# An attention, routed-experts and bilinear kernel: the first expert's rows taken from PSUM, tags gathered once, the last expert's outputs by block

**Trace summary.** One profiled execution on the slowest core, in us unless ns is written; L12 is line 12 of the kernel. 1 busy time (PEld: TensorE's weight loads), 2 busy tenths in 40 slices (PEclk: granted clock), 3 DMA queues, 4 the chain that ended last, 5 costly groups with the idle time before them and its releaser, 6 DMA issues.

```text
span 622.2 us, 10348 instructions
## 1 busy us (share of the span) xinstructions
PE 560.4 (90%) x3876; PEld 496.6 (80%) x3877; DVE 368.7 (59%) x910; ACT 274.7 (44%) x571; POOL 40.5 (7%) x51
## 2 busy tenths in 40 slices
PE   0564878899999986999999999999999999999996
PEld 0232555899999984999999998888888888888886
DVE  5999999777667645888888876444422222121211
ACT  5656475712222224777877775443332121321112
POOL 1000000001111116000000000000001000110002
PEclk9867899999999988999999999899999999999999
DMA  8990035493222115566677734222001000010001
GB/s 334 397 337 1 2 152 146 133 309 83 65 62 58 41 30 171 167 241 194 217 239 240 222 123 154 76 77 76 1 1 51 1 0 1 14 39 1 0 1 51
DMA packets 42201, 70.10 MB, mean 113 GB/s; under 512 B 12976, under 2 KB 35248, under 8 KB 41456
## 3 DMA queue, kind: packets, MB, share of 16 engines
q1 hardware_dynamic: 40624, 64.80, 31.7%
q0 software_dynamic: 1536, 4.73, 2.4%
HBM read 52.97 MB, written 16.55 MB: 112 GB/s over the span
## 4 chain that ended last, share of the span: by engine, by line
PE 80%; DVE 13%; ACT 3%; DMA 2%; issue 1%; POOL 0%; SPq 0%; DVEq 0%; ACTq 0%; POOLq 0%
PE psum L1208 25%; PE psum L1181 12%; PE psum L1006 10%; PE psum L1041 10%; PE psum L815 4%; PE psum L649 4%; PE psum L789 3%; DVE region L357 3%; PE psum L819 2%; PE psum L442 2%; DVE region L362 2%; PE psum L834 2%; PE psum L690 1%; DVE region L406 1%; PE psum L945 1%
## 5 line engine op out<-in xcount | busy, mean ns | idle before, releaser
L1223 DVE TENSOR_TENSOR ga<-ga,psum 128x512 f32<-128x512 f32 x36 | 24.8, 688 | 134.1 <-PE psum L1208 134.1
L1227 ACT ACTIVATE gh<-ga 128x512 fp32r<-128x512 f32 x36 | 22.8, 632 | 82.4 <-DVE ga L1223 77.9
L265 PE MATMUL psum<-region,ident 128*128 128x384 f32 (+1 forms) x42 | 23.3, 646 | 39.4 <-ACT region L275 28.4
L1221 ACT ACTIVATE ga<-psum 128x512 f32<-128x512 f32 x36 | 21.5, 598 | 76.3 <-PE psum L1208 76.3
L1041 PE MATMUL psum<-hh,w2h 128*128 128x224 f32 x192 | 54.1, 282 | 0.0
L1006 PE MATMUL psum<-xh,w1h 128*128 128x224 f32 x192 | 52.9, 275 | 1.3 <-DVE xl L955 1.3
L1006 PE MATMUL psum<-xh,w1l 128*128 128x224 f32 x192 | 52.8, 275 | 0.8 <-issue 0.8
L1006 PE MATMUL psum<-xl,w1h 128*128 128x224 f32 x192 | 52.7, 274 | 0.0
L1041 PE MATMUL psum<-hh,w2l 128*128 128x224 f32 x192 | 52.6, 274 | 0.0
L1041 PE MATMUL psum<-hl,w2h 128*128 128x224 f32 x192 | 52.5, 273 | 0.0
L265 PEld LDWEIGHTS psum<-region,ident 128*128 128x128 f32 x42 | 10.3, 262 | 48.6 <-issue 21.0
(11 more groups left out here) (185 smaller groups left out, 1475.3 us busy)
## 6 DMA issues: line engine op xcount, KB each, us to landing
raw<-w SPq DMA_DIRECT2D x14, 1536.0 KB, 6.9
sorted_x<-region SPq DMA_DIRECT2D x8, 579.0 KB, 11.2
queries<-qk SPq DMA_DIRECT2D x4, 1152.0 KB, 17.4
xrow<-sorted_x SPq DMA_DIRECT2D x7, 579.0 KB, 3.9
region<-x_rows SPq DMA_DIRECT2D x14, 288.0 KB
queries<-w SPq DMA_DIRECT2D x2, 1536.0 KB, 10.8
x_rows<-region SPq DMA_DIRECT2D x5, 576.0 KB, 2.8
region<-a SPq DMA_DIRECT2D x2, 1152.0 KB, 8.6
```

The source lines that it names most:

```text
L265: nc.tensor.matmul(x, ident[:], x0[:, cut], start=True, stop=False)
L1221: m = act.done(ss.activation(ga[f % 2][:], ba[:, 0:TT], ACT.Copy))
L1223: m = dve.done(tt(ga[f % 2][:], ga[f % 2][:], bb[:, 0:TT], ALU.mult))
L1227: m = act.done(ss.activation(gh[f % GB3][:], ga[f % 2][:], ACT.Copy))
```

**Old kernel.**

| what | value |
|---|---|
| median of 3 runs | 623.33 us (621.14 to 624.69) |
| the profiled execution's own time | 623.43 us |
| its span, first to last instruction | 622.2 us |
| mean granted clock of TensorE | 0.969 |
| PE busy with products | 560.4 us |
| DVE, ACT, POOL busy | 368.7, 274.7, 40.5 us |
| bytes moved by DMA | 70.10 MB, mean 113 GB/s |

**Reference program.**

```python
# 1: complex decaying state, per head (2 x 8 heads, 768 steps, 48 wide)
S_re, S_im = ar * S_re - ai * S_im + k_t v_t^T, ar * S_im + ai * S_re
y_t = q_t @ S_re
# 2: eight experts, N = 1536 tokens, D = 384, F = 1024, CAP = 384 rows each
expert = argmax(x @ w_gate); gate = softmax(x @ w_gate)[expert]
row = number of earlier tokens of the same expert     # dropped if row >= CAP
out[token] = gate * (relu(x @ w1[expert]) @ w2[expert])
# 3: bilinear, 384 -> 1536 -> 384
y = ((x @ w_a) * (x @ w_b)) @ w_out
```

**Patch.** Three parts. **First**, expert 0's rows no longer come through `xrow`. In the turn of unit 30 SP waits for the scatters of 14 chunks and loads expert 0's rows into `rows_0`; POOL holds the scatter of chunk 14 until this load is in (`s_row0`). PE transposes them into three PSUM banks (`turn_first`, nine products), one bank per block c. For chunks 14 and 15 DVE compares the numbers 0 to 383 (`slots`) with each token's row number, which gives a one-hot matrix (`hot`), and PE adds `X` times `hot` to each bank (`add_late`, six products of 384 columns). ACT and DVE split the banks into `xh` and `xl` after part 0 of `w1`. The five products on the identity go, the split of `w1` comes behind the last `add_late`, and unit 31's products now stand ahead of chunk 14's `ranks`.

**Second**, no expert's tags are transposed. One DMA copies all tags of the kept rows to `kept_tags` (3072 pieces of 8 bytes, DRAM to DRAM), DVE works out in nine small operations which row each output row is, and POOL gathers the tags with 12 indirect DMAs. DVE computes `back` and `gate2` in part 10 of the first tile.

**Third**, `outputs` of the last expert computes parts 0 to 3 as before and then ends the blocks c one after the other (`by_block`). Each block is split when its own sum ends, and the first product of the bilinear stage waits block by block.

```diff
+            s_row0 = sem("s_row0")
+            LATE = TAU - 2
+            rows_bank = [bank[i] for i in (2, 3, 6)]
...
+                if t >= LATE:
+                    dve.wait(m_slots)
+                    m_hot[t] = dve.done(vv.tensor_scalar(hot[t - LATE], slots, rank[:, t:t + 1], None, ALU.is_equal))
                 m_slot[t] = dve.done(vv.tensor_copy(sloti[:, t:t + 1], rank[:, t:t + 1]))
                 pool.wait(m_den, m_slot[t], m_yx[(t + 1) * GB - 1])
                 if t == 0:
                     pool.wait(m_tok)
                     g.wait_ge(s_zero, 16 * (E + 1))
+                if t == LATE:
+                    g.wait_ge(s_row0, 16)
                 g.indirect_dma_start(out=sorted_x.rearrange("e n c -> (e n) c"),
                                      out_offset=bass.IndirectOffsetOnAxis(ap=sloti[:, t:t + 1], axis=0),
                                      in_=X[:, t, :], in_offset=None).then_inc(s_sc, 16)
+
+            def turn_first(c):
+
+                if c == 0:
+                    nc.tensor.wait_ge(s_row0, 16)
+                    pe.wait(m_sc[NUNIT - 2], m_sc[NUNIT - 1], m_add[max(m_add)])
+                for i in range(XT_N):
+                    nc.tensor.matmul(rows_bank[c][:, i * P:(i + 1) * P], rows_0[:, i, c * P:(c + 1) * P], ident[:],
+                                     start=i == 0, stop=False)
+
+            def add_late(t, c):
+
+                pe.wait(m_hot[t])
+                m_part_x[c] = pe.done(nc.tensor.matmul(rows_bank[c][:, 0:CAP], X[:, t, c * P:(c + 1) * P], hot[t - LATE],
+                                                       start=False, stop=t == TAU - 1))
 
...
+                if n == NUNIT // 2 + 1:
+                    pool.wait(m_y[NUNIT // 2 - 1])
+                    m_slots = pool.done(g.iota(slots, pattern=[[1, CAP]], base=0, channel_multiplier=0,
+                                               allow_small_or_imprecise_dtypes=True))
+                if n == NUNIT - 2:
+                    assert len(m_slot) == LATE
+                    sp.wait_ge(pe.sem, m_y[NUNIT // 2 - 1][1])
+                    sp.wait_ge(s_sc, 16 * LATE)
+                    sp.dma_start(rows_0, sorted_x[0, 0:CAP, :].rearrange("(i p) c -> p i c", p=P)).then_inc(s_row0, 16)
...
-                if n % GB == 1 and done >= 0 and n > GB:
+                if n % GB == 1 and done >= 0 and n > GB and n != NUNIT - 1:
                     ranks(done, m_turned_z)
                     place_chunk(done)
                 if n < NUNIT:
...
+                if n == NUNIT - 1:
+                    ranks(done, m_turned_z)
+                    place_chunk(done)
+                    turn_first(0)
+                if n == NUNIT:
+                    turn_first(1)
+                    turn_first(2)
                 if turned is not None:
                     logits(turned)
+                if n == NUNIT:
+                    add_late(LATE, 0)
+            add_late(LATE, 1)
+            add_late(LATE, 2)
             pe.wait(m_tk[TAU - 1], m_so[TAU - 1])
             m_tl = pe.done(nc.tensor.matmul(rk, onesb[:], so[:, TAU - 1, :], start=True, stop=True))
             kept, cumk, fst, one8 = (total[:, :, i] for i in range(4))
+            for c in range(KC):
+                add_late(TAU - 1, c)
             pe_chunks, dve_chunks = pe.n, dve.n
...
             pe_done, dve_done = (pe, pe_chunks, False), (dve, dve_chunks, False)
+            act.wait(pe_done, dve_done)
+            nc.scalar.wait_ge(s_w1, 16)
+            m_w1, m_x0 = [], []
+            for f in range(NF):
+                m_w1.append(split(*piece1(f, True)))
+                if f == 0:
+                    for c in range(KC):
+                        act.wait(m_part_x[c])
+                        m_x0.append(split(xh[:, c, :], xl[:, c, :], rows_bank[c][:, 0:CAP]))
             sp.wait_ge(pe.sem, pe_chunks)
             sp.wait_ge(dve.sem, dve_chunks)
             sp.wait_ge(s_sc, 16 * TAU)
-            for i in range(XT_N):
-                sp.dma_start(xrow[:, i, :], sorted_x[0, i * P:(i + 1) * P, :]).then_inc(s_row0[i], 16)
-            act.wait(pe_done, dve_done)
-            nc.scalar.wait_ge(s_w1, 16)
-            m_w1 = [split(*piece1(f, True)) for f in range(NF)]
+            load_rows(1)
             sp.wait_ge(dve.sem, m_w1[-1][1])
             load1(1)
...
+        pool.done(g.memset(tag[:], FAR))
+        m_at = pool.done(g.iota(at_row[:], pattern=[[P, NT]], base=0, channel_multiplier=1,
+                                allow_small_or_imprecise_dtypes=True))
...
-            nc.tensor.transpose(b[0:2, KC * P:(KC + 1) * P], xrow[:, i, DM:ROW], ident[:])
             for c in range(KC):
                 m = nc.tensor.transpose(b[:, c * P:(c + 1) * P], xrow[:, i, c * P:(c + 1) * P], ident[:])
             return pe.done(m)
...
-        pe.wait(m_lx[-1])
-        for i in (0, 0, 1, 2, 3):
-            nc.tensor.matmul(bank[i][:, 0:CAP], ident[:], ident[:].unsqueeze(1).broadcast_to([P, XT_N, P]),
-                             start=True, stop=True)
         pe.wait(m_first)
-        act.wait(m_tags)
-        m_t0 = []
-        for i in range(XT_N):
-            nc.tensor.wait_ge(s_row0[i], 16)
-            m_t0.append(turn_tile(i, bank[4 + i]))
-        for i in range(XT_N):
-            m_x0 = split_tile(i, bank[4 + i], m_t0[i], 0)
-        sp.wait_ge(pe.sem, m_t0[-1][1])
-        load_rows(1)
...
-                pe.wait(m_x)
...
                     for c in range(KC):
+                        if f == 0 and c < len(m_x):
+                            pe.wait(m_x[c])
...
-            m_p = (pe, pe.n + tiles + 1, pe.reg is not None)
+            m_p = [(pe, pe.n + (c + 1 if last else tiles + 1), pe.reg is not None) for c in range(KC)]
...
+            def by_block(cols):
+                for f in range(NF // 2):
+                    pe.wait(m_h[f])
+                    for c in range(KC):
+                        w2_mm(cols, f, c)
+                for c in range(KC):
+                    for f in range(NF // 2, NF):
+                        pe.wait(m_h[f])
+                        m = w2_mm(cols, f, c)
+                    assert pe.done(m) == m_p[c]
 
...
-            sized(n, mm)
+            sized(n, by_block if last else mm)
...
-            act.wait(m_p)
+            m_y = []
             for c in range(KC):
+                act.wait(m_p[c])
                 m = act.done(ss.activation(yh[:, c, bass.ds(at_act, CAP)], bank[YB0 + c][:, 0:CAP], ACT.Copy))
                 dve.wait(m)
-                m_y = dve.done(tt(yl[:, c, bass.ds(at_dve, CAP)], bank[YB0 + c][:, 0:CAP],
-                                  z32(yh[:, c, bass.ds(at_dve, CAP)]), ALU.subtract))
...
+        s_kept = sem("s_kept")
+        sp.dma_start(kept_tags, sorted_x[:, 0:CAP, DM:ROW]).then_inc(s_kept, 16)
...
-        m_tagged = (act, act.n, False)
         m_y = outputs(E - 1, True)
-        pe.wait(m_tagged)
-        tag = bank[7][:, 0:2 * NT].rearrange("p (i c) -> p i c", c=2)
+        kept, fst = total[:, :, 0], total[:, :, 2]
...
+        dve.done(vv.tensor_copy(edge[:, 0:E - 1], fst[:, 1:E]))
+        dve.done(tt(edge[:, E - 1:E], fst[:, E - 1:E], kept[:, E - 1:E], ALU.add))
+        dve.done(vv.tensor_scalar(skip[:, 0:E - 1], kept[:, 0:E - 1], -1.0, float(CAP), ALU.mult, ALU.add))
+        m = dve.done(vv.memset(skip[:, E - 1:E], float(2 * E * CAP)))
+        dve.wait(m)
+        D_(tt(past[:], at_row[:].unsqueeze(2).broadcast_to([P, NT, E]),
+              edge[:].unsqueeze(1).broadcast_to([P, NT, E]), ALU.is_ge))
+        D_(tt(past[:], past[:], skip[:].unsqueeze(1).broadcast_to([P, NT, E]), ALU.mult))
+        D_(vv.tensor_reduce(out=gate2[:], in_=past[:], axis=AXX, op=ALU.add))
+        D_(tt(gate2[:], gate2[:], at_row[:], ALU.add))
+        m = dve.done(vv.tensor_copy(source[:], gate2[:]))
+        s_tag = sem("s_tag")
+        pool.wait(m)
+        g.wait_ge(s_kept, 16)
         for i in range(NT):
-            m = nc.tensor.transpose(tag[:, i, :], tags[:, i * P:(i + 1) * P], ident[0:2, 0:2])
-        m = pe.done(m)
-        dve.wait(m)
-        dve.done(vv.tensor_copy(back[:], tag[:, :, 1]))
-        D_(vv.tensor_scalar(gate2[:], tag[:, :, 0], 1e-9, None, ALU.add))
-        D_(vv.reciprocal(gate2[:], gate2[:]))
-        m_rows = D_(tt(gate2[:], gate2[:], gate2[:], ALU.mult))
+            g.indirect_dma_start(out=tag[:, i, :], out_offset=None, in_=kept_tags.rearrange("e n k -> (e n) k"),
+                                 in_offset=bass.IndirectOffsetOnAxis(ap=source[:, i:i + 1], axis=0),
+                                 bounds_check=E * CAP - 1, oob_is_err=False).then_inc(s_tag, 16)
...
-            act.wait(m_rows)
-            pe.wait(m_y)
...
+                            if first_tile and f == 0:
+                                pe.wait(m_y[c])
...
+                    if first_tile and f == NF2 - 2:
+                        vv.wait_ge(s_tag, 16 * NT)
+                        dve.done(vv.tensor_copy(back[:], tag[:, :, 1]))
```

(26 more changed lines are left out.)

29 lines of the change are left out of this document (15 added, 14 removed).

**Estimate beforehand.** PE, busy 560.4 of 622.2 us, was taken as the bound, with its waits and low clock. Expert 0's rows 3.1, tags 2.3, gap 2.3 and clock 1.8 made 9.5 us off 623.43: 613.8 us, range 610.3 to 617.8.

**Effect.** The kernel now needs 1.1% less time.

| | kernel before | changed kernel |
|---|---|---|
| median of 20 runs | 623.58 us (620.76 to 626.30) | 616.48 us (614.09 to 623.74) |
| ratio after / before | | 0.9894, 95% interval 0.9872 to 0.9916 |
| profiled execution, its span | 623.43, 622.2 us | 616.16, 614.9 us |
| mean granted clock | 0.969 | 0.976 |

The change gains 7.1 us by the medians and 7.3 by the profiled executions; forecast were 9.5, with 613.8 us and a range of 610.3 to 617.8. The 20 executions of the changed kernel fall into two groups by their mean granted clock: 14 at 0.973 to 0.978 take 614.1 to 616.9 us, 6 at 0.960 to 0.963 take 621.0 to 623.7. The profiled one belongs to the first.

What follows compares the result with a forecast made beforehand.

Steps and rivals of the forecast that it cites:

- Tags: In the outputs of seven experts, 21 tag transposes of 0.11 us leave dense PE: 2.3 us gained.
- Gap: Between last expert and first tile, PE's pause of 2.3 us goes if the third block's split is hidden.
- Clock behind it: In the first tile's first 36 products, the clock does not fall without the pause: 1.8 us gained.
- Step 1: Unit 31's products, no longer behind chunk 14's choice, start at 227.42 and end at 228.74.
- Step 2: Expert 0's row load: 14th scatter in at 227.54, load takes 3.9 us, rows in at 231.44.
- Step 3: Behind the row wait, four transpose groups and gate products at low clock end at 235.62, 1.5 us later than before.
- Step 4: Behind the gate products, the first one-hot product sticks out 0.48 us past DVE's choice, reaching 237.75.
- Step 5: Ahead of expert 0, five more one-hot products at full clock take 3.45 us, to 241.2.
- Steps 6 and 7: At expert 0's start, splits and part 0 end at 244.0, 3.8 us earlier; w1's later split gives back 0.7, net 3.1.
- the first rival: Behind unit 31, the clock stays low until the one-hot products end: 3.45 us more, 617.3; chance 0.20.
- The clock did not fall at the border: Rival: clock falls at the block border or in expert 0 all the same, 1.8 us back, 615.6; chance 0.10.
- The tag copy: Rival: its 8-byte pieces block SP's queue before group 3's weights, free to about 190 ns each; 640 us, chance 0.03.

Runs made afterwards that it cites:

- e2_whole_fed: e1_whole with three products on the identity put into PE's gap ahead of the first tile; 621.06 us, 0.9961 of the kernel before.
- e3_fed_rows: Changed kernel with four products on the identity ahead of PE's wait for expert 0's rows; 616.50 us, 0.9884 of the kernel before.
- e1_whole: Changed kernel with its third part undone, the last expert's outputs ending together again; 624.37 us, 0.9982 of the kernel before.
- e6_late13: Changed kernel with the row load after 13 scatters instead of 14 and nine one-hot products instead of six; 613.10 us, 0.9830 of the kernel before.
- c_late13: e6_late13 measured again without edit, on one chip with c_changed; 614.58 us, 0.9839 of the kernel before.
- c_changed: The changed kernel measured again without edit, on one chip with c_late13; 618.10 us, 0.9918 of the kernel before.
- e7_fed_both: e3_fed_rows with two more products on the identity ahead of expert 0's first product; 616.05 us, 0.9878 of the kernel before.
- e8: e6_late13 with two products on the identity ahead of expert 0's first product; 615.05 us, 0.9862 of the kernel before.
- e4: Changed kernel with the 21 tag transposes put back on PE alone, results unread; 619.62 us, 0.9955 of the kernel before.
- e5_rows_old: Changed kernel with its first part undone, expert 0's rows through xrow after all 16 scatters; 619.86 us, 0.9932 of the kernel before.

**Why the prediction was right or wrong.**

**The expert stage and the border were right.** Tags: 2.3 forecast, 2.22 and 2.30 measured. Gap: 2.3, measured 2.30 and 2.39. Clock behind it: 1.8, measured 1.56 and 1.53. The two were separated by e2_whole_fed. The first tile starts directly behind the last L1083, and DVE's nine small operations and POOL's gathers are waited for by nobody there.

**The first part was right in sum, less so in its steps.** By the old trace's axis (1.94 taken off):

- Step 1, unit 31's products end at 228.74: PE's wait of 3.14 ahead of 233.98 began at 230.84, so 228.90.
- Step 2, rows in at 231.44: PE goes on at 232.04. The scatter took 3.56 from its issue and not 2.92; the load 3.75 where 3.9 was taken. "Later than 232" was a sign of being wrong; the rows landed at 232.00, on that very line, 0.6 late.
- Step 3, gate products' end at 235.62: 236.51, by 0.60 from step 2 and 0.30 more time. The low clock that it took was there, for 3.4 us. e3_fed_rows shows it worth 1.5.
- Step 4, the second one-hot product at 237.75: 237.76. The first was hidden under DVE's choice, since the clock was back; that made up for step 3.
- Step 5, the end of the one-hot products at 241.2: 243.16 - 1.94 = 241.22. Full clock, five for 3.46.
- Steps 6 and 7, 3.8 gained by the end of part 0 and 0.7 given back: 72 products and their waits take 8.92 where they took 8.30, so 0.62 given back, of a gain of 246.49 - 242.97 = 3.52 at expert 0's first product. Net 2.90 against 3.1. Only about half of the 0.62 is the wait for `hl` that was forecast (below, 244.5 to 254, changed kernel); the rest lies in parts 0 and 1, which take 2.4 us where they took 2.1. That the sum of step 7 fits is partly luck.

```profile
PEld psum L1051 <- DVE hl L1062: 0.3, 1, 0.3
```

**The terms and 0.26 behind them add up to 9.2, and 7.3 were seen.** The 1.94 us between lie ahead of the attention loop: the first scatter is already late by as much. The clock changes level several times between 20 and 70 us in every trace, at slightly different places: from 27 to 34 us it is 0.51 in the old trace and 0.76 in the new one. The changed kernel run again has 0.52 there, issues the first scatter at 136.40, 0.12 behind the old trace, and its own time is 614.55, within 0.8 us of the forecast. That is not the whole answer. The forecast of 613.8 lies below the fastest of all 32 executions of the changed kernel (614.09), and the first group's median of 615.7 is 1.9 above it. In the eleven traces of the changed kernel and its versions the first scatter is 0.1 to 2.2 us later than in the one trace of before, 1.3 on average. So some 1.3 us of the difference lie ahead of the loop, which no step of the sum names; whether the kernel before has it too in other executions, or the change brings it, is open.

**What failed is the price and the chance of the first rival**, that the clock stays low until the one-hot products end (3.45 more, 617.3, chance 0.20). The chance was about right at first sight (6 of 20 executions, then 5 or 6 of 12), but the price was not: the low clock runs on past the one-hot products, through ACT's and DVE's split into the first 4.2 us of expert 0's products, and the gate products are slower too; together 6.3 us, so 621 to 624. The argument against it, that dense products bring the clock back as in the old trace, does not hold: in e1_whole PE was busy in every microsecond from 233 to 246 and it did not come back until 253. And with a third of the executions or more, it is no longer a rival beside the forecast but a part of the median: the median of 20 was 616.48 and that of the 12 later ones 618.10, while the median of the first group's 14 is 615.7. The forecast had taken the low clock as one outcome for all executions, where each execution has its own.

**The other rivals.** The rows were never late by 2.7 us (the load took 3.72 to 3.80 in seven traces, the scatter 0.6 more than forecast in the profiled one). The clock did not fall at the border, nor in expert 0 of the changed kernel's two traces; it did in expert 0 of e3_fed_rows and e6_late13, behind pauses of the same length (1.75 us), and not in c_late13's. The tag copy took at most 83 ns of an engine per piece (15.9 us / 192), where it would have begun to cost at 190; 98 ns by c_changed's 18.8 us, part of it beside group 3's loads. The Trainium skill (DMA: Bandwidth & Descriptors, Specifications) has a transfer below 512 bytes read, modify and write; taken as two passes it would have given 30 us for the copy. The trace does not agree with that price: up to 15.9 us is near the 15 that one pass at this queue's mean of 78 ns a packet gives.

**What was left in the kernel.** The wait for the rows is not worth its length only: the second group of executions goes with it. In the kernels in which PE has work there (e3, e6, e7, e8 and e6 again) none of 29 executions was in the group at 0.96; in those in which it stands (the changed kernel twice, e1, e2, e4), 32 of 68 executions were (at 0.966 or less). Feeding PE in the wait (e3, e7) and ending the wait (e6, e8) both do it, so it is PE's standing there and not the moved load. It is not the only way to a long low stretch, as e5_rows_old shows, where the old course of rows has low stretches of its own. e6_late13 beats both kernels: 613.1 and 614.6 us, 10.7 and 9.8 us below before.

**The stall in expert 1: partly open.** "issue" there is 0 to 2.31 us. The traces say where it stands and what ends it. In all ten traces that have it, it comes after 1738 to 1741 products of PE's whole stream, though that is 20 to 35 products into expert 1, by how many products a version has put in ahead. And its end follows the end of one packet of 16 KB of the instruction queue by 1.22 to 1.45 us in every one (packet 265.06 to 266.03 in the changed kernel, PE goes on at 267.36; 263.20 to 264.17 and 265.39 in e7_fed_both). In e1_whole and e5_rows_old PE reaches this place late, and it too goes on 1.25 and 1.33 us behind the packet, with a gap of 0.3 us at most. So PE waits there for its own code, an inference from these times, and what is won ahead of this place is partly lost at it. What sets the time of the packet is open: the DMA share is above 1.0 around it in all of them, e1_whole and e5_rows_old too. No version moved these loads.

**What to carry to other kernels.**

A wait of about 3 us on TensorE cost more than its length here, and not the same in each execution (and e5_rows_old had long low stretches without one): look at all executions' mean clocks before the profiled one is taken for the kernel, and price a low clock through everything up to the next dense stage, not just to the end of the next few products. The cure that paid was to start the load a step earlier and add the missing part by more arithmetic, so that PE has real work throughout; products on the identity in the pause gave the clock back too, but no time in the median here. When two medians differ by more than the edited place explains, count the executions by clock first.

**What was not expected of the hardware.**

- The granted clock stayed at 0.50 for 20.5 us (232 to 253 in e1_whole), with PE busy in every microsecond from 233 to 246, and in other executions of the same code path it was back after 3.4.
- The stall "issue" in expert 1: 0.83 (twice), 0.85, 1.31, 1.34, 1.71, 1.71, 1.88, 2.09 and 2.31 us, and none in the chain of two versions. It stands at one place of PE's stream (after 1738 to 1741 products) and ends 1.22 to 1.45 us after one packet of the instruction queue. What was won ahead of expert 1 was given back there by up to 1.5 us.
- 3072 pieces of 8 bytes, DRAM to DRAM, took up to 15.9 us from the first piece to landing (18.8 in a second profile), at 3 GB/s.
